# A chunked delta-rule kernel: the inverse's base level made by GpSimd in two operations, and state sums and level copies in another order on VectorE

## The chip, the cores and the metric

The kernel runs on one core of one Trainium2 chip. The time is the device time of one execution in microseconds (us), and of several executions the median is given. The engines are named as in the profile: PE is TensorE, DVE VectorE, ACT ScalarE, POOL GpSimd, SP SyncE. Each has its own queue of instructions, worked off in order, and they meet only at semaphores.

## The reference, cut to what matters

Three layers follow each other. The first is a linear attention with a delta rule over 32 heads, 768 steps and 48 features; the second and the third are two feed-forward layers on the 3072 tokens (a gated one, and one with 8 experts).

```python
k_n = k / (norm(k) + 1e-6)
for t in range(S):                                   # S = 768, state 48 x 48 per head
    y[t]  = q[t] @ state
    state = state + beta[t] * outer(k_n[t], v[t] - state.T @ k_n[t])
```

Only the first layer is touched by the change.

## The kernel before, in words

**Tiling.** The 768 steps are cut into 12 chunks of 64, and the function `iterations` writes a body of instructions 12 times (passes n = 0 to 11). The 32 heads are laid out as 16 columns of two heads (64 partitions each), and these in two halves h = 0 and 1 of eight columns, so a tile of one half is 128 partitions x 8 blocks of 64, 512 elements. Within a chunk the steps depend on each other through a triangular 64 x 64 system, whose inverse is built by doubling: a base level with 2 x 2 blocks, then levels of 4, 8, 16, 32 and 64 (`NL` = 5), and one Newton step in higher precision.

**One pass.** Pass n builds the inverse of chunk n, finishes chunk n - 1 (right side, solution, state, output: the functions `rhs`, `chain_*`, `state`, `y_copy`), and prepares chunk n + 1 (`gram` on PE, `matrix` on DVE, which makes the matrix `nA` and the masked query products; `high` on ACT and `low` on POOL, which split `nA` in a 16-bit high and low part for PE). The last two passes also hold pieces of the second layer, taken out of a generator with `next(late)`.

**A level of the doubling** for one half goes round three engines: PE multiplies (`level_p`, line 458, into `vps`), DVE writes the masked result over the level before (`grow`, a predicated copy, line 381), PE multiplies again (`level_t`, line 454), and ACT copies the product from PSUM (`tt_copy`, line 284, and `t_copy`, line 287) for the next `level_p`. On the first two levels DVE makes the transposed copy itself (`turn`, line 386). The halves alternate.

**The base level** is made by `start` on DVE: a predicated copy of `nA` into `T0` under the mask of the 2 x 2 blocks (line 374; `T0` holds the unit matrix elsewhere from the start), and a transposition into `V` (line 376). After the last level PE computes the residue of the Newton step (`newton_e`, lines 497 and 500), DVE copies it (`residue`, line 391), and PE goes on with `chain_ks` (line 514), `newton_c` (line 454 with `E`), the first `level_p` of the next pass and the next `gram` (line 468).

**The scale factors** of chunk n + 2 go the way POOL squares and partly sums (`square`, lines 209 and 214), DVE sums (`square_sums`, line 353), ACT root (`root`, line 275), DVE adds and inverts (`inverse`, lines 358 and 360), POOL multiplies (`coefs` lines 119 and 121, `scales` line 222). POOL also scales the right side (`weigh`, line 238), on which `chain_u` on PE (line 523) waits, and the values (line 225).

The order on each engine is written out by hand in its body. On DVE it was, in passes 1 to 9: `rhs` and `grow` of level 1 for both halves, `matrix(n+1, 0)` twice, two rounds of `turn` and `grow`, `matrix(n+1, 1)` for both column groups q, `grow(3, 0)`, `state(0)`, `grow(3, 1)`, `state(1)`, `square_sums`, `start(n+1, 0)`, `grow(4, 0)`, `grow(4, 1)`, `start(n+1, 1)`, `inverse`, `residue` twice. No planner or cost model sets it.

Of the kernel before, what the change touches and what calls it, by code (L numbers as in the profile page):

```python
# [22 lines left out]
C = 64  # L23
# [23 lines left out]
def attention(nc, ctx, k_tok, v_tok, beta_tok, k_feat, q_feat, consts, x_dram, gps, vps, ops, y_cp):  # L47
# [61 lines left out]
    def left(n, k): return n + k < NCH  # L109
# [92 lines left out]
    def gpsimd(pool, late):  # L202
        def clear(h, par):
            pool.memset(HL[h][par][:].bitcast(F32), 0.0).then_inc(hl_clear, 1)
        def square(n, b, rnd):

            pool.wait_ge(k_in[b], rnd * 48 + 48)
            if not I(n, 1): pool.wait_ge(kss_done, n)
            pool.tensor_tensor(ksq[:], kraw[:, b], kraw[:, b], ALU.mult).then_inc(ksq_done, 1)
            if not I(n, 1):  # L210
                for step in range(2):
                    half = D >> step + 1
                    pool.wait_ge(ksq_done, 3 * n - 1 + step)
                    pool.tensor_tensor(ksq[:, :, 0:half], ksq[:, :, 0:half], ksq[:, :, half:2*half], ALU.add).then_inc(ksq_done, 1)
        def scales(n, b):

            if I(n, 1): pool.wait_ge(const_in, 16)
            pool.wait_ge(coef_done, n + 1)
            if not I(n, 1): pool.wait_ge(lo_done[1], n * 2)
            for h in range(2):  # L220
                if not I(n, 1): pool.wait_ge(a_done[h], n * 2)
                pool.tensor_tensor(CM[h][:], coef[:, b, units(h)].unsqueeze(2).to_broadcast([128, HP, C]), lower.unsqueeze(1).to_broadcast([128, HP, C]), ALU.mult).then_inc(cm_done, 1)
        def values(n, b, rnd):
            pool.wait_ge(v_in[b], rnd * 32 + 32)
            pool.tensor_tensor(vraw[:, b], vraw[:, b], norm[:, n % 2].unsqueeze(2).to_broadcast([128, NP, D]), ALU.mult).then_inc(vn_done, 1)
        def low(n, par, h):

            pool.wait_ge(hi_done[h], (n + 1) * 2)
            for g in range(2):
                if g == 1: pool.wait_ge(lo_done[h], n * 2 + 1)  # L230
                elif h == 1: pool.wait_ge(lo_done[0], n * 2 + 2)
                elif left(n, 1): pool.wait_ge(ksq_done, 3 * n + 4)
                else: pool.wait_ge(vn_done, n + 1)
                pool.tensor_tensor(HL[h][par][rows[g], 1, :, g], nA[h][rows[g]], HL[h][par][rows[g], 0, :, g], ALU.subtract).then_inc(lo_done[h], 1)  # L234
        def weigh(m, b, h):
            if h == 0: pool.wait_ge(lo_done[1], min(NCH, m + 2) * 2)
            pool.wait_ge(r_done[h], m + 1)
            pool.tensor_tensor(R[h][:], R[h][:], coef[:, b, units(h)].unsqueeze(2).to_broadcast([128, HP, D]), ALU.mult).then_inc(rs_done, 1)
        for h in range(2): clear(h, 0)
        square(0, 0, 0)  # L240
        for h in range(2): clear(h, 1)
        scales(0, 0)
        square(1, 1, 0)
        for h in range(2): low(0, 0, h)
        pool.wait_ge(lo_done[1], 2)
        coefs(pool, 1, 1)
        scales(1, 1)
        for h in range(2):
            pool.memset(US[h][:, 0], 0.0).then_inc(us_clear, 1)
        values(0, 0, 0)  # L250
        values(1, 1, 0)
        for h in range(2):
            pool.memset(US[h][:, 1:NBUF, 1], 0.0).then_inc(us_clear, 1)
        def body(n, b, rnd, par):
            if not I(n, 1):
                for h in range(2): weigh(n - 1, (b - 1) % NBUF, h)
                if left(n, 1): values(n + 1, *at(b, rnd, 1))
            if left(n, 2): square(n + 2, *at(b, rnd, 2))
            if left(n, 1):
                for h in range(2): low(n + 1, 1 - par, h)  # L260
            if left(n, 2):
                pool.wait_ge(lo_done[1], n * 2 + 4)
                coefs(pool, n + 2, at(b, rnd, 2)[0])
                scales(n + 2, at(b, rnd, 2)[0])
        iterations(pool, body)
        next(late)
        for h in range(2): weigh(NCH - 1, (NCH - 1) % NBUF, h)

    def scalar(act, late):
        def preset(part):  # L270
            act.activation(part, eye64.unsqueeze(1).to_broadcast([128, HP, C]), ACT.Copy).then_inc(v_preset, 1)
        def root(n):

            act.wait_ge(kss_done, n + 1)
            act.activation(knorm[:], kss[:], ACT.Sqrt).then_inc(root_done, 1)
# [38 lines left out]
        def body(n, b, rnd, par):  # L314
            m, bm = n - 1, (b - 1) % NBUF
            chain = not I(n, 1); more = left(n, 1)
            for h in range(2):
                if chain: solution(m, h)
            for h in range(2): tt_copy(n, 0, h)
            if not more: next(late)  # L320
            if chain: u_copy(m, bm, 0)
            tt_copy(n, 1, 0)
            tt_copy(n, 1, 1)
            if chain: u_copy(m, bm, 1)
            if more: high(n + 1, 1 - par, 0)
            else: next(late)
            for h in range(2):
                tt_copy(n, 2, h); t_copy(n, 2, h)
            if more: high(n + 1, 1 - par, 1)
            else: next(late)  # L330
            for h in range(2):
                tt_copy(n, 3, h); t_copy(n, 3, h)
            if left(n, 2): root(n + 2)
            tt_copy(n, 4, 0); t_copy(n, 4, 0)
            tt_copy(n, 4, 1)
            if chain: y_copy(m, 0)
            t_copy(n, 4, 1)
            if chain: y_copy(m, 1)
        iterations(act, body)
        next(late)  # L340
# [6 lines left out]
    def vector(dve, late):  # L347
# [21 lines left out]
                dve.tensor_tensor(KQ[rows[g], b, g, 1, ug], wide[rows[g], q, :, 1], upper[rows[g]].unsqueeze(1).to_broadcast([C, HQ, C]), ALU.mult).then_inc(bank_read[q], 1)  # L369
        def start(n, h):  # L370

            dve.wait_ge(a_done[h], n * 2 + 2)
            if I(n, 1): dve.wait_ge(v_preset, 2)
            dve.copy_predicated(T0[h][:], mask(0), nA[h][:]).then_inc(v0_done[h], 1)
            dve.wait_ge(v0_done[h], n + 1)
            dve.transpose(V[h][:, 0], T0[h][:]).then_inc(t0_done, 1)
        def grow(n, l, h):

# [31 lines left out]
        def body(n, b, rnd, par):  # L410
# [9 lines left out]
                for q in range(2): matrix(n + 1, nb, 0, q)  # L420
            for h in range(2):
                turn(n, 0, h)
                grow(n, 1, h)
            if not chain:
                for q in range(2): matrix(1, nb, 0, q)
            for h in range(2):
                turn(n, 1, h)
                grow(n, 2, h)
            for q in range(2):
                if more: matrix(n + 1, nb, 1, q)  # L430
                else: next(late)
            if chain and I(n, 2): dve.wait_ge(us_clear, 4)
            for h in range(2):
                grow(n, 3, h)
                if chain: state(m, bm, h)
            if not more: next(late)
            if left(n, 2): square_sums(n + 2)
            if more: start(n + 1, 0)
            for h in range(2): grow(n, 4, h)
            if more: start(n + 1, 1)  # L440
            if left(n, 2): inverse(n + 2)
            for h in range(2): residue(n, h)
        iterations(dve, body)
# [889 lines left out]
```

## Time and profile before

| what | us |
|---|---|
| median of 3 runs | 1101.29 |
| lowest and highest run | 1094.86, 1104.49 |
| the profiled execution's own time | 1098.1 |
| its span in the trace | 1096.2 |

| engine | busy us | share of the span |
|---|---|---|
| PE | 1037.0 | 95% |
| DVE | 597.5 | 55% |
| POOL | 433.2 | 40% |
| ACT | 420.2 | 38% |

The shares are means over stages with different limits. The first layer's twelve passes lie in the first 323 us of the span; the rest is the two feed-forward layers. In a row of the timeline, an instruction's duration can overlap the next one's start by some hundredths of a microsecond, so the distance between two starts is the cost of an instruction in a row of them.

### The profile page before, as it was taken

What the parts mean: (1) busy time and instruction counts of PE and PEld (TensorE: products, weight loads), DVE (VectorE), ACT (ScalarE), POOL (GpSimd) and SP (SyncE); (2) the same over time, 40 slices, a digit from 0 to 9 for tenths busy, and PEclk for the clock granted to TensorE, in tenths of its full rate; (3) what the DMA queues carried; (4) which work ended last, traced back from release to release, by engine and by line L of the source; (5) the groups of instructions that cost most, each with busy time, mean ns of one, the idle gap of its engine ahead of it and who ended that gap; (6) DMA issues with size and microseconds to landing.
All of it is one profiled execution on the core that took longest, in us unless ns stands there. A gap on an engine that the chain in (4) does not pass through costs nothing.

```text
span 1096.2 us, 28781 instructions
## 1 busy us (share of the span) xinstructions
PE 1037.0 (95%) x12430; PEld 925.4 (84%) x12430; DVE 597.5 (55%) x1092; ACT 420.2 (38%) x705; POOL 433.2 (40%) x394
## 2 busy tenths in 40 slices
PE   5989998989889999999999999999989999999996
PEld 4878887878878888888888888887979999999995
DVE  7899888989825526235245245253533445444521
ACT  4666665666445422213223213222232334323310
POOL 8755555554322421422422413424243435344421
PEclk9999999999889999999999999999989999999998
DMA  8232333333404203100000000000053443344101
GB/s 201 69 91 77 87 97 87 84 99 91 146 17 139 80 8 144 30 29 8 23 29 8 22 29 1 1 30 1 22 198 106 154 162 108 87 137 161 54 16 28
DMA packets 41830, 81.11 MB, mean 74 GB/s; under 512 B 9455, under 2 KB 29695, under 8 KB 41688
## 3 DMA queue, kind: packets, MB, share of 16 engines
q1 hardware_dynamic: 36840, 68.62, 21.1%
q0 software_dynamic: 4864, 10.65, 3.5%
q8 instruction: 98, 1.61, 0.7%
q14 instruction: 28, 0.23, 0.1%
HBM read 65.07 MB, written 15.58 MB: 74 GB/s over the span
## 4 chain that ended last, share of the span: by engine, by line
PE 81%; DVE 11%; issue 3%; POOL 1%; DMA 1%; ACT 0%; SPq 0%; POOLq 0%; DVEq 0%; ACTq 0%
PE gps L1127 14%; PE vps L1127 13%; PE ops L1143 12%; PE ops L1229 12%; PE vps L1240 12%; DVE V L381 3%; PE gps L468 2%; DVE KQ L369 2%; PE vps L454 2%; PE ops L1164 2%; DVE US L402 2%; PE ops L514 2%; PE vps L458 2%; PE ops L454 1%; PE gps L1170 1%
## 5 line engine op out<-in xcount | busy, mean ns | idle before, releaser
L834 POOL TENSOR_TENSOR hl<-hf,hh 128x512 fp32r<-128x512 f32 x62 | 81.1, 1308 | 260.7 <-ACT hh L912 260.7
L1127 PE MATMUL gps<-XT,WG 128*128 128x512 f32 x648 | 163.9, 397 | 2.9 <-POOL XT L823 2.9
L1127 PE MATMUL vps<-XT,WG 128*128 128x512 f32 x648 | 158.9, 389 | 0.0
L1127 PEld LDWEIGHTS vps<-XT,WG 128*128 128x128 f32 x648 | 121.6, 188 | 25.3
L1127 PEld LDWEIGHTS gps<-XT,WG 128*128 128x128 f32 x648 | 120.2, 189 | 26.5 <-POOL XT L823 3.0
L1049 DVE TENSOR_TENSOR gs<-gps,sig 128x512 f32<-128x512 f32 x72 | 49.8, 691 | 151.3 <-ACT sig L905 151.3
L1108 DVE SCALAR_TENSOR_TENSOR h2l<-vps,h2h 128x480 fp32r<-128x480 f32 x64 | 42.1, 657 | 110.7 <-ACT h2h L943 110.7
L284 ACT ACTIVATE Tt<-vps 128x512 f16<-128x512 f32 x120 | 71.7, 598 | 79.4 <-PE vps L454 78.6
L1143 PE MATMUL ops<-WO,hh 128*128 128x400 f32 x480 | 97.6, 345 | 0.0
L943 ACT ACTIVATE h2h<-vps 128x480 fp32r<-128x480 f32 x64 | 36.5, 570 | 154.0 <-PE vps L1240 153.9
L1143 PEld LDWEIGHTS ops<-WO,hh 128*128 128x128 f32 x480 | 88.1, 188 | 5.0 <-POOL hl L834 0.3
L912 ACT ACTIVATE hh<-hf 128x512 fp32r<-128x512 f32 x62 | 39.2, 632 | 135.4 <-DVE hf L1053 135.4
L905 ACT ACTIVATE sig<-gps 128x512 f32<-128x512 f32 x72 | 43.0, 598 | 125.3 <-PE gps L1127 125.3
L1229 PE MATMUL ops<-W2h,h2h 128*120 128x384 f32 x256 | 86.7, 339 | 0.0
L1229 PE MATMUL ops<-W2h,h2l 128*120 128x384 f32 x256 | 86.4, 337 | 0.0
L381 DVE CAST_PREDICATED V<-cst,vps 128x512 f16<-128x512 uint32 x120 | 80.1, 675 | 11.4 <-PE vps L458 9.8
L1229 PE MATMUL ops<-W2l,h2h 128*120 128x384 f32 x256 | 86.2, 337 | 0.0
L234 POOL TENSOR_TENSOR HL<-nA,HL 64x512 f16<-64x512 f32 x48 | 55.9, 1164 | 57.2 <-ACT HL L281 54.9
L1053 DVE TENSOR_TENSOR hf<-vps,gs 128x512 f32<-128x512 f32 x72 | 49.8, 692 | 52.3 <-PE vps L1127 49.8
L1240 PE MATMUL vps<-X2h,W2h 128*128 128x480 f32 x192 | 74.1, 386 | 0.5 <-POOL X2l L854 0.5
L1240 PE MATMUL vps<-X2h,W2l 128*128 128x480 f32 x192 | 73.5, 383 | 0.0
L1240 PE MATMUL vps<-X2l,W2h 128*128 128x480 f32 x192 | 73.0, 380 | 0.0
(182 smaller groups left out, 2078.2 us busy)
## 6 DMA issues: line engine op xcount, KB each, us to landing
raw<-in_w_experts SPq DMA_DIRECT2D x32, 768.0 KB, 6.4
kvraw<-in_k SPq DMA_DIRECT2D x24, 192.0 KB, 2.5
kvraw<-in_v SPq DMA_DIRECT2D x24, 192.0 KB, 2.5
x<-Y SPq DMA_DIRECT2D x48, 96.0 KB, 2.3
xr<-x SPq DMA_DIRECT2D x24, 192.0 KB, 2.4
KQ<-in_k_feat SPq DMA_DIRECT2D x22, 192.0 KB, 3.0
KQ<-in_q_feat SPq DMA_DIRECT2D x22, 192.0 KB, 3.7
x<-yo SPq DMA_DIRECT2D x5, 768.0 KB, 3.7
```

The source lines that it names most:

```text
L234: pool.tensor_tensor(HL[h][par][rows[g], 1, :, g], nA[h][rows[g]], HL[h][par][rows[g], 0, :, g], ALU.subtract).then_inc(lo_done[h], 1)
L284: act.activation(Tt[h][:], pb[h], ACT.Copy).then_inc(tt_cp[h], 1)
L381: dve.copy_predicated(V[h][:, l + 1], mask(l + 1), pb[h]).then_inc(v_done[h], 1)
L834: pool.tensor_tensor(low(n), hf[:, f % 2], high(n), ALU.subtract).then_inc(hl_done, 1)
L905: act.activation(sig[:, f % 2], gps[:, f % 2], ACT.Sigmoid).then_inc(sigmoid_done, 1)
L1049: dve.tensor_tensor(gs[:], gps[:, f % 2], sig[:, f % 2], ALU.mult).then_inc(gs_done, 1)
L1053: dve.tensor_tensor(hf[:, f % 2], vps[:, f % 2], gs[:], ALU.mult).then_inc(h_done, 1)
L1108: dve.scalar_tensor_tensor(h2l[:, place2(n, f)], vps[:, f % 2, 0:TW], 0.0, h2h[:, place2(n, f)], ALU.max, ALU.subtract).then_inc(hl2_done, 1)
L1127: mm = pe.matmul(out, WG[:, f // 4, 2 * lo + which, k*512+(f%4)*128:k*512+(f%4+1)*128], X[:, par, k], start=(k == 0 and i == 0), stop=(k = ...
L1143: mm = pe.matmul(ops[:, t, 0:DL], A[:, f % 2, t*128:(t+1)*128], WO[:, f, lo], start=(f == 0 and i == 0), stop=(f == FT - 1 and i == 2))
L1229: mm = pe.matmul(ops[0:TP, j, 0:DM], Hm[:, place2(n, f), j*TP:(j+1)*TP], W[par][:, KT*F2+f*DM:KT*F2+(f+1)*DM], start=(f == 0 and i == 0), ...
L1240: mm = pe.matmul(vps[:, f % 2, 0:TW], W[par][:, k*F2+f*128:k*F2+(f+1)*128], X[:, par, k], start=(k == 0 and i == 0), stop=(k == KT-1 and i ...
```

## The change

GpSimd gets a new function `base`, which makes `T0` in two operations: `nA` times the mask of the 2 x 2 blocks (a table of floats, repeated over the eight blocks), and then the unit matrix added, in place, in 16 bits. VectorE's predicated copy stays for chunk 0 alone. On POOL the order becomes `low(0)`, `base(0)`, `base(1)`, `low(1)`. On DVE the state sums, `matrix(n+1, 1, q=1)`, `square_sums` and both `start` change places, on ACT `high(n+1, 1)` goes behind the copies of level 3 and `root` behind the last `t_copy`. In pass 0 the first `matrix` goes ahead of the second level.

```diff
+        def base(n, h):
+            pool.wait_ge(a_done[h], n * 2 + 2)
+            pool.wait_ge(tt_mm[h], (n - 1) * NL + 1)
+            pool.tensor_tensor(T0[h][:], nA[h][:], cst[:, 3*C:4*C].unsqueeze(1).to_broadcast([128, HP, C]), ALU.mult).then_inc(v0_done[h], 1)
+            pool.wait_ge(v0_done[h], n * 2)
+            pool.tensor_tensor(T0[h][:], T0[h][:], eye64.unsqueeze(1).to_broadcast([128, HP, C]), ALU.add).then_inc(v0_done[h], 1)
...
-                for h in range(2): low(n + 1, 1 - par, h)
+                low(n + 1, 1 - par, 0)
+                pool.wait_ge(lo_done[0], n * 2 + 4)
+                for h in range(2): base(n + 1, h)
+                pool.wait_ge(v0_done[1], n * 2 + 3)
+                low(n + 1, 1 - par, 1)
...
-            if more: high(n + 1, 1 - par, 1)
-            else: next(late)
+            if not more: next(late)
             for h in range(2):
                 tt_copy(n, 3, h); t_copy(n, 3, h)
-            if left(n, 2): root(n + 2)
+            if more: high(n + 1, 1 - par, 1)
             tt_copy(n, 4, 0); t_copy(n, 4, 0)
             tt_copy(n, 4, 1)
             if chain: y_copy(m, 0)
             t_copy(n, 4, 1)
+            if left(n, 2): root(n + 2)
             if chain: y_copy(m, 1)
...
-            dve.wait_ge(a_done[h], n * 2 + 2)
-            if I(n, 1): dve.wait_ge(v_preset, 2)
-            dve.copy_predicated(T0[h][:], mask(0), nA[h][:]).then_inc(v0_done[h], 1)
-            dve.wait_ge(v0_done[h], n + 1)
+            if I(n, 1):
+                dve.wait_ge(a_done[h], 2)
+                dve.wait_ge(v_preset, 2)
+                dve.copy_predicated(T0[h][:], mask(0), nA[h][:]).then_inc(v0_done[h], 1)
+            dve.wait_ge(v0_done[h], 2 * n + 1)
             dve.transpose(V[h][:, 0], T0[h][:]).then_inc(t0_done, 1)
...
                 turn(n, 0, h)
+                if not chain and h == 0: matrix(1, nb, 0, 0)
                 grow(n, 1, h)
-            if not chain:
-                for q in range(2): matrix(1, nb, 0, q)
+            if not chain: matrix(1, nb, 0, 1)
...
-            for q in range(2):
-                if more: matrix(n + 1, nb, 1, q)
-                else: next(late)
+            if more: matrix(n + 1, nb, 1, 0)
+            else: next(late)
             if chain and I(n, 2): dve.wait_ge(us_clear, 4)
-            for h in range(2):
-                grow(n, 3, h)
-                if chain: state(m, bm, h)
+            if chain: state(m, bm, 0)
+            for h in range(2): grow(n, 3, h)
+            if more: matrix(n + 1, nb, 1, 1)
+            else: next(late)
+            if chain: state(m, bm, 1)
             if not more: next(late)
+            for h in range(2): grow(n, 4, h)
             if left(n, 2): square_sums(n + 2)
-            if more: start(n + 1, 0)
-            for h in range(2): grow(n, 4, h)
-            if more: start(n + 1, 1)
+            if more:
+                for h in range(2): start(n + 1, h)
             if left(n, 2): inverse(n + 2)
             for h in range(2): residue(n, h)
```

## Rows read from the trace of the kernel before

**Rows 1.** Busy time by stretch: from:to, length, each engine's busy us, PE's clock.

```profile
0.00:41.60 41.60, 27.90 (x548) 24.55 (x549) 32.48 (x63) 23.12 (x43) 33.64 (x39) 1.00 0.65 158
136.60:160.30 23.70, 21.55 (x726) 19.33 (x726) 21.47 (x42) 15.21 (x29) 13.19 (x15) 1.00 0.36 89
281.70:323.20 41.50, 37.18 (x854) 34.62 (x854) 23.83 (x44) 20.04 (x37) 14.04 (x10) 0.84 0.33 95
323.20:1096.00 772.80, 755.70 (x3810) 673.35 (x3810) 326.96 (x578) 225.07 (x337) 258.08 (x212) 0.99 0.20 64
```

**Rows 2.** DVE by line, 41.6 to 281.7 us: count, busy, mean ns, idle before.

```profile
L374 DVE CAST_PREDICATED T<-cst,nA 128x512 f16<-128x512 uint32 x20 | 14.6, 731 | 0.0
...
L391 DVE CAST_PREDICATED E<-cst,vps 128x512 f16<-128x512 uint32 x20 | 13.7, 691 | 6.5 <-PE vps L500 6.5
```

**Rows 3.** DVE's timeline in the sixth pass: start us, duration us, instruction, idle before.

```profile
139.45 0.42 DVE L367 TENSOR_TENSOR nA<-gps,CM 128x256 f32<-128x256 f32 x1 [0.27 <-PE gps L468]
...
147.45 0.42 DVE L367 TENSOR_TENSOR nA<-gps,CM 128x256 f32<-128x256 f32 x1
...
149.92 0.69 DVE L381 CAST_PREDICATED V<-cst,vps 128x512 f16<-128x512 uint32 x1
...
151.71 0.67 DVE L381 CAST_PREDICATED V<-cst,vps 128x512 f16<-128x512 uint32 x1
...
153.47 0.34 DVE L353 TENSOR_REDUCE kss<-ksq 128x16 f32<-128x192 f32 x1
153.74 0.68 DVE L374 CAST_PREDICATED T<-cst,nA 128x512 f16<-128x512 uint32 x1
...
155.08 1.25 DVE L381 CAST_PREDICATED V<-cst,vps 128x512 f16<-128x512 uint32 x2
156.25 0.68 DVE L374 CAST_PREDICATED T<-cst,nA 128x512 f16<-128x512 uint32 x1
...
157.60 0.13 DVE L358 TENSOR_SCALAR norm<-knorm 128x16 f32<-128x16 f32 x1
...
158.50 1.37 DVE L391 CAST_PREDICATED E<-cst,vps 128x512 f16<-128x512 uint32 x2 [0.48 <-PE vps L500]
```

**Rows 4.** PE's timeline in the same pass.

```profile
150.11 0.41 PE L458 MATMUL vps<-Tt,HL 128*128 128x64 f16 x8
...
156.39 0.44 PE L454 MATMUL vps<-V,T 64*64 64x64 f16 x16
...
159.08 0.96 PE L514 MATMUL ops<-US,KQ 48*64 48x48 f32 x26
159.83 0.22 PE L454 MATMUL ops<-E,T 64*64 64x64 f16 x2
```

**Rows 5.** ACT's timeline in the same pass.

```profile
154.12 0.22 ACT L275 ACTIVATE knorm<-kss 128x16 f32<-128x16 f32 x1
156.27 0.60 ACT L284 ACTIVATE Tt<-vps 128x512 f16<-128x512 f32 x1 [1.94 <-PE vps L454]
...
158.57 0.53 ACT L299 ACTIVATE Y<-ops 128x384 f32<-128x384 f32 x1
```

**Rows 6.** POOL's timeline in the same pass.

```profile
147.94 2.38 POOL L234 TENSOR_TENSOR HL<-nA,HL 64x512 f16<-64x512 f32 x2 [3.87 <-ACT HL L281]
...
158.76 2.04 POOL L222 TENSOR_TENSOR CM<-coef,cst 128x512 f32<-128x512 f32 x2
```

**Rows 7.** Line 834 on POOL, whole trace: ns minimum/median/maximum.

```profile
L834 POOL TENSOR_TENSOR hl<-hf,hh x62: 1269/1290/2336, 332.9 to 723.2; 128x512 fp32r<-128x512 f32 x62
```

**Rows 8.** POOL's timeline in the first 41.6 us.

```profile
5.76 1.83 POOL L204 MEMSET HL<- 128x1024 f32 x2
...
32.49 5.40 POOL L234 TENSOR_TENSOR HL<-nA,HL 64x512 f16<-64x512 f32 x4
```

**Rows 9.** DVE's timeline in the first 41.6 us.

```profile
7.09 0.54 DVE L358 TENSOR_SCALAR norm<-knorm 128x16 f32<-128x16 f32 x1 [0.28 <-ACT knorm L275]
...
37.95 0.69 DVE L374 CAST_PREDICATED T<-cst,nA 128x512 f16<-128x512 uint32 x1
```

## The prediction

> **What bounds the kernel now.** I read the page's shares first, then the busy times by stretch, then the waits and one pass on every engine's timeline. PE's 95% of the span says little about the change: the stretch behind 323.2 us, 772.8 us of the span, is PE's [rows 1], and the change touches nothing in it. The twelve passes in front of it are another matter. In the sixth pass DVE is busy 21.47 of 23.70 us, PE 21.55, POOL 13.19 and ACT 15.21 [rows 1]: two engines near full, so the order in which they hand over decides. DVE's line of idle times shows where: of its idle time in ten passes the largest single piece with one cause is 6.5 us ahead of the residue's copy, waiting for PE [rows 2].
>
> The timeline makes two parts of a pass. From the first `matrix` (139.45) to the last `grow` (starts up to 156.25) DVE runs practically without a hole: **DVE's part** [rows 3]. Behind it, PE needs `level_t`, an output product, the residue, `chain_ks` (159.08), `newton_c` (159.83) and the next `gram` in one chain: **PE's part**; DVE waits 0.48 us for it at 158.50 [rows 3, 4]. What is taken off DVE helps only in DVE's part; in PE's part there is a hole that can hide some DVE work.
>
> **The change part by part**, in the sixth pass's times.
>
> *Taken out of DVE's part.* `square_sums` costs 0.27 (153.47 to 153.74), and `start(0)` with its transposition 1.34 (153.74 to 155.08) [rows 3]. Both leave: 1.61 us. They come back behind the last `grow` as sum (0.27) and two transpositions (about 0.65 each), where `start(1)` (156.25 to 157.60, 1.35) stood before: 1.6 instead of 1.35, in PE's part.
>
> *Moved inside DVE's part.* Two `matrix` halves cost 2.47 (147.45 to 149.92), 1.24 each; a `grow` and a `state` together 1.79 (149.92 to 151.71), and two `grow` 1.17 (155.08 to 156.25) [rows 3]. The new order is: matrix half to 148.7, `state(0)` to 149.8, `grow(3,0)` to 150.4. `grow(3,1)` needs PE's product at 150.11, ready 150.55 [rows 4]: a new wait of 0.1. Then 151.2, second matrix half 152.4, `state(1)` 153.5, both `grow` of level 4 to 154.75. Between two levels of one half there are now some 3 us of other DVE work, and one trip over PE and ACT takes about 2 (the last `grow` ends near 156.3, the residue is there at 158.50 after such a trip [rows 3]), so no level waits. DVE's part is shorter by 1.5.
>
> *PE's part.* The last `level_t` starts at 154.9 instead of 156.39, so `newton_c` could start 3.44 later, at 158.33 [rows 4]. It waits for DVE's copy of the residue, and in front of that copy DVE now has `inverse`, which waits for ACT's `root`. `root` was long done at 154.12; now it is behind the last `t_copy`. ACT started its first copy of level 4 at 156.27 and the one in root's new place at 158.57, 2.30 later [rows 5]. From 154.8: root 157.1 to 157.35, `inverse` 157.4 to 157.75 (0.13 and 0.25), the first half of the copies 0.66 more: 158.4. That is 0.1 behind PE. Gain so far 1.4 a pass. `high(1)` now lies in ACT's queue between the level-3 copies, which can begin at 151.0 behind `grow(3,0)` and its product, and that level-4 copy: six operations of about 0.6 [rows 5] end at 154.6, just in time.
>
> *Added to POOL.* Four operations on 128x512 per pass that no row shows. The cheapest near row is 1.02 for a product with two repeated operands (2.04 for two), the dearest 1.29 for two full 32-bit operands; `low` with one 16-bit operand takes 1.15 [rows 6, 7]. I take 1.15, since both new operations have one repeated table and 16-bit output; ends 1.02 and 1.29. `low(0)` starts at 147.94, when ACT releases it, as before, and takes 2.39. The four take 4.6 and some 0.3 of gaps, so `T0` of half 1 is there at 155.1; its transposition comes at about 155.6, so it is hidden. `low(1)` ends at 157.6 (157.1 to 158.15 for the ends). Queued behind it are `coefs` and `scales` (2.04 [rows 6]), which wait for `inverse` at 157.75 anyway; they end near 160.5, and the next `matrix` needs them at 161.7. POOL's busy time becomes 13.19 + 4.6 = 17.8 of 22.4.
>
> *A collision.* `inverse` starts with a tensor_scalar that takes 0.13 alone. At 7.09 it took 0.54, and ended at 7.63, when POOL's memsets (5.76 to 7.59) were over [rows 3, 8, 9]: it waited for POOL. In the new order it comes at 157.4, and `low(1)` runs until 157.6. So 0.1 more is lost, with the dearest POOL price 0.65, with the cheapest nothing. The removed line 374 had such meetings too: four `low` operations took 5.40 where twice 2.39 would be 4.8 [rows 6, 8], and its mean is 731 ns against 680 [rows 2, 3]; they go, worth at most 0.1 a pass, which I leave out. The Trainium skill, SBUF — State Buffer, section "Who interferes with whom", says that a VectorE instruction in a two-port mode, tensor_scalar among them, and a GpSimd instruction block each other for the whole instruction; the 0.54 agrees with that, and by it alone, with `low(1)` unluckily placed, up to one `low` operation would be lost each pass.
>
> *First and last passes.* In pass 0 the earlier `matrix` frees PE's next product, worth up to 1.5. But POOL is late there: `low(0)` starts at 32.49 [rows 8], so `base(1)` ends at 32.5 + 2.4 + 4.6 + 0.2 = 39.7, and DVE had half 1's base level in hand at 37.95 [rows 9]. 1.75 later, of which the passes' slack takes most: I count zero, ends 1.5 gained and 1.0 lost. Pass 10 has no sums or roots: 1.34 - 0.1 = 1.2. Pass 11 is filled with PE work of the second layer (0.84 of the clock in that stretch [rows 1]); DVE's moved pieces are behind it: zero.
>
> **Sum:** 9 x 1.3 + 1.2 + 0 = 12.9 us. Against the profiled execution, 1098.1 becomes 1085.2. That execution lies 3.2 below the median of three; I put the gain on the median: **1088**.
>
> **The rivals.**
> 1. *The new wait eats it.* DVE stands at `inverse`, for `root` and POOL, while PE waits for the residue. For it: only 0.1 to 0.2 of air at three places (ACT before level 4, root, `low(1)`). Against it: each is late by little. With the dearest POOL price a pass gains 0.75, in all 9 x 0.75 + 1.2 - 1.0 = 7: 1094. If the three add up to 1.4 late, nothing is left: 1101.
> 2. *POOL becomes the bound, slower.* Place: `low(1)`'s end. The residue's copy could start as late as 158.5 + 0.66 = 159.15 before without holding PE (its end 159.17 met a PE that came at 159.83 [rows 3, 4]), so the point is POOL operations of 153.0 + 4x + 0.25 = 159.15, x = 1.48 us. For it: `low` operations that meet DVE's line 374 are longer, some 0.5 over four [rows 8], and line 834 has one of 2.34 [rows 7]. Against: 2 of the 3 nearest prices are below 1.2, and line 374 is gone. With 1.75 for each, a pass loses 4 x 0.27 = 1.1, in all 10 and 2 in pass 0: 1113. The Trainium skill, GPSIMD Engine Reference, section "Engine selection", sends two-operand elementwise work to VectorE because GpSimd is about half as fast; the rows agree (0.68 on DVE against 2.3 for the pair), and what that costs is this case.
> 3. *More than forecast.* No loss in PE's part, and pass 0 gains: 9 x 1.6 + 1.3 + 1.5 = 17.2: 1084.
> 4. *PE is the bound in all of the pass*, so that shorter DVE work only turns to waits ahead of `grow`: no change, 1101. PE's 21.55 of 23.70 speaks for it, DVE's unbroken row against it.
>
> **How the numbers follow.** The forecast (10 to 16 gained) 0.50; rival 1 0.26, of it 0.18 with 5 to 10 gained; rival 2 0.09; rival 3 0.06; rival 4 0.09. The range takes in rival 3 with some room for a median of few runs, rival 1's gaining part and reaches no change at its edge, with rival 2 and half of the cases that gain nothing left out: 1081 to 1101. What a measurement of this kernel can tell from no change is about 1%, 11 us. Over 1% faster is rival 3 and most of the forecast (0.42): 0.48. Over 1% slower is nearly all of rival 2: 0.08. Within 1%: 0.44.
>
> **What would show it.** In the changed trace: passes of about 22.4 us; no line 374 behind 20 us; the two `grow` of level 4 back to back some 1.5 us earlier after the first `matrix`; the new operations on POOL at 1.0 to 1.3 us each; the idle time ahead of DVE's line 391 gone, a short one ahead of line 358, or 358 longer than 0.13. Wrong would be: passes of 23.7; POOL's `low(1)` ending behind DVE's `inverse` by more than 1 us; new idle time ahead of line 381 or ahead of PE's `newton_c`.

## The result, and the profile after

The changed kernel takes 1094.75 us (median of 19 runs, 1089.69 to 1108.25), the kernel before 1101.38 (19 runs on the same chip). The ratio is 0.9948, with a 95% interval of 0.9929 to 0.9967: a gain of some 5.7 us, 6.6 by the medians, where the prediction had 13. (Two of its 19 runs, over 1.5% above its fastest, are slow ones, which the ratio leaves out and the median does not.) The time lies inside the range given, and the sign is the one forecast; the size is half.

The profiled execution has a span of 1089.5 us instead of 1096.2. The passes, taken from one first `rhs` on DVE to the next, are the natural units. The clean passes are the shortest of passes 1 to 9, in the kernel before and in the second trace four within 0.02 us of each other:

| stretch | before | after | after, second trace |
|---|---|---|---|
| pass 0, up to its end | 41.60 | 42.36 | 42.54 |
| passes 1 to 10 | 240.1 | 232.7 | 231.9 |
| their clean passes | 23.55 | 22.65 | 22.64 |
| pass 11 | 34.9 | 34.4 | 36.1 |
| from there to the second layer's first product | 6.6 | 6.6 | 6.6 |
| the rest | 773.0 | 773.4 | 773.3 |

So the change is at work where it was expected. A clean pass gains 0.9 us (23.55 less 22.65), where the pass forecast, 22.4, meant 1.15, and pass 0 loses 0.8. The sum counted 1.3, since it took its pass at 23.70. In passes 1 to 9 the two traces gain 5.1 and 5.4 us where the sum had 11.7, and in pass 10 they gain 2.2 and 2.8 where it had 1.2. Busy time by stretch in the changed kernel (columns as in [rows 1]), the rows of pass 1, pass 5 and pass 11:

```profile
42.36:66.23 23.87, 23.00 (x725) 20.81 (x726) 20.31 (x40) 15.20 (x29) 18.64 (x21) 0.93 0.29 73
...
135.40:158.61 23.21, 22.14 (x726) 19.85 (x726) 19.70 (x39) 15.20 (x29) 17.81 (x19) 1.00 0.35 89
...
275.09:309.48 34.39, 32.27 (x745) 30.02 (x746) 21.41 (x38) 16.43 (x30) 8.52 (x4) 0.85 0.38 111
```

Against [rows 1] DVE is down from 21.47 to 19.70 us of a pass and POOL up from 13.19 to 17.81, as worked out. In pass 1 the granted clock of PE is 0.93, and its busy time is 23.00 for the same instructions; before it was 1.00 and 21.76.

Who waited for whom between 41 and 280 us of the changed kernel (engine and line, releaser: total us, times, longest; 2.1 of PE's 2.7 us are the end of pass 0):

```profile
DVE norm L369 <- ACT knorm L286: 13.1, 9, 1.8
PE ops L467 <- DVE E L403: 2.7, 2, 2.1
```

DVE by line from 40 to 280 us of the changed kernel (columns as in [rows 2]):

```profile
L393 DVE CAST_PREDICATED V<-cst,vps 128x512 f16<-128x512 uint32 x103 | 69.6, 679 | 8.2 <-PE vps L471 6.7
L388 DVE STREAM_TRANSPOSE V<-T 128x512 f16<-128x512 f16 x21 | 14.2, 695 | 2.9 <-POOL T L241 2.9
L403 DVE CAST_PREDICATED E<-cst,vps 128x512 f16<-128x512 uint32 x22 | 13.6, 657 | 0.7 <-PE vps L513 0.7
L369 DVE TENSOR_SCALAR norm<-knorm 128x16 f32<-128x16 f32 x10 | 3.2, 322 | 13.1 <-ACT knorm L286 13.1
```

Here the lines are those of the changed kernel: 369 is the sum in `inverse` (358 before), 403 the residue's copy (391 before). The 6.5 us that DVE waited for PE ahead of the residue [rows 2] are 0.7 now. In their place DVE stands 13.1 us ahead of `inverse`, and the sum itself takes 322 ns in the mean, where it took 132 before. PE's waits for DVE fell from 15.1 to 1.2 us in passes 1 to 10.

A clean pass of the second trace of the changed kernel (the run `e1_after_again` below) shows the chain. DVE's timeline, from the first `matrix` (139.50) over the `grow` pair of level 4 (153.02) to the residue's copy (158.16):

```profile
139.50 0.42 DVE L378 TENSOR_TENSOR nA<-gps,CM 128x256 f32<-128x256 f32 x1 [0.26 <-PE gps L481]
...
153.02 1.27 DVE L393 CAST_PREDICATED V<-cst,vps 128x512 f16<-128x512 uint32 x2
154.21 0.34 DVE L364 TENSOR_REDUCE kss<-ksq 128x16 f32<-128x192 f32 x1
154.48 0.69 DVE L388 STREAM_TRANSPOSE V<-T 128x512 f16<-128x512 f16 x1
155.49 0.71 DVE L388 STREAM_TRANSPOSE V<-T 128x512 f16<-128x512 f16 x1 [0.33 <-POOL T L241]
157.12 0.84 DVE L369 TENSOR_SCALAR norm<-knorm 128x16 f32<-128x16 f32 x1 [0.91 <-ACT knorm L286]
157.99 0.25 DVE L371 RECIPROCAL kinv<-norm 128x16 f32<-128x16 f32 x1
158.16 1.22 DVE L403 CAST_PREDICATED E<-cst,vps 128x512 f16<-128x512 uint32 x2
```

POOL's timeline of the same stretch:

```profile
148.00 2.38 POOL L234 TENSOR_TENSOR HL<-nA,HL 64x512 f16<-64x512 f32 x2 [3.43 <-ACT HL L292]
150.47 1.28 POOL L239 TENSOR_TENSOR T<-nA,cst 128x512 f16<-128x512 f32 x1
151.82 1.16 POOL L241 TENSOR_TENSOR T<-T,cst 128x512 f16<-128x512 f16 x1
152.94 1.28 POOL L239 TENSOR_TENSOR T<-nA,cst 128x512 f16<-128x512 f32 x1
154.30 1.16 POOL L241 TENSOR_TENSOR T<-T,cst 128x512 f16<-128x512 f16 x1
155.54 2.38 POOL L234 TENSOR_TENSOR HL<-nA,HL 64x512 f16<-64x512 f32 x2
```

And PE's:

```profile
157.38 1.14 PE L527 MATMUL ops<-US,KQ 48*64 48x48 f32 x32
158.84 0.44 PE L467 MATMUL ops<-E,T 64*64 64x64 f16 x16 [0.33 <-DVE E L403]
```

`low(1)` runs from 155.54 to 157.92. The sum of `inverse` starts at 157.12, when the root is there, and ends at 157.96, when `low(1)` is over: 0.84 us for 16 elements a partition. This is a wait at no semaphore, so the engines meet in one more place than the description ahead of the prediction names. The residue's copy starts behind it at 158.16, and PE's `newton_c` at 158.84, 1.46 behind `chain_ks` at 157.38, where 0.75 was the distance before [rows 4]. That is 0.7 us of PE's chain in this pass. The Trainium skill, SBUF — State Buffer, section "Who interferes with whom", says of such a pair that the one that comes second is blocked for the whole of the other; that the sum ends 0.04 behind `low(1)`, 0.84 instead of 0.13, agrees.

Pass 0 of the changed kernel, on DVE:

```profile
35.82 0.34 DVE L364 TENSOR_REDUCE kss<-ksq 128x16 f32<-128x192 f32 x1
37.33 0.71 DVE L388 STREAM_TRANSPOSE V<-T 128x512 f16<-128x512 f16 x1 [1.16 <-POOL T L241]
39.80 0.71 DVE L388 STREAM_TRANSPOSE V<-T 128x512 f16<-128x512 f16 x1 [1.76 <-POOL T L241]
40.43 0.59 DVE L369 TENSOR_SCALAR norm<-knorm 128x16 f32<-128x16 f32 x1
```

PE's timeline there:

```profile
38.64 1.14 PE L527 MATMUL ops<-US,KQ 48*64 48x48 f32 x32
41.91 0.44 PE L467 MATMUL ops<-E,T 64*64 64x64 f16 x16 [2.14 <-DVE E L403]
```

And the busy time by stretch (columns as in [rows 1]; the figure behind POOL's count is PE's granted clock):

```profile
38.00:42.00 4.00, 1.86 (x55) 1.60 (x55) 2.21 (x6) 0.47 (x2) 3.77 (x4) 1.00 0.13 37
42.00:46.00 4.00, 4.00 (x112) 3.78 (x114) 2.75 (x5) 1.19 (x2) 3.77 (x7) 0.72 0.22 54
46.00:50.00 4.00, 4.00 (x108) 3.67 (x104) 3.39 (x8) 2.08 (x4) 3.92 (x4) 0.85 0.19 54
```

DVE waits 1.16 and 1.76 us for POOL's base level, PE stands idle for 2.14 us ahead of `newton_c`. It is busy for 1.86 of the 4 us from 38 on, and then works at 0.72 and 0.85 of its full 2.4 GHz, so in part at 1.2 GHz, for the next 8 us.

### The profile page after: what moved, and what is told of

Same layout as the page of the kernel before. It is cut to its first block, busy times and chain, and to the rows that moved or that the text cites. A ratio compares the mean times of both kernels' runs of the same rounds, so it can differ in the third digit from the quotient of the medians.

```text
span 1089.5 us, 28825 instructions
## 1 busy us (share of the span) xinstructions
PE 1039.6 (95%) x12430; PEld 927.9 (85%) x12430; DVE 579.6 (53%) x1070; ACT 420.5 (39%) x705; POOL 484.7 (44%) x438
## 4 chain that ended last, share of the span: by engine, by line
PE 87%; POOL 3%; issue 3%; ACT 2%; DVE 2%; DMA 2%; SPq 1%; POOLq 0%; DVEq 0%; ACTq 0%
PE gps L1140 14%; PE vps L1140 14%; PE ops L1156 12%; PE ops L1242 12%; PE vps L1253 12%; PE vps L471 3%; PE ops L553 3%; PE vps L467 3%; PE gps L481 3%; PE ops L1177 2%; PE ops L527 2%; PE ops L467 2%; PE ops L536 2%; PE ops L544 1%; PE gps L1183 1%
## 5 line engine op out<-in xcount | busy, mean ns | idle before, releaser
L1140 PEld LDWEIGHTS vps<-XT,WG 128*128 128x128 f32 x648 | 121.6, 188 | 25.3
L1140 PEld LDWEIGHTS gps<-XT,WG 128*128 128x128 f32 x648 | 120.2, 189 | 26.5 <-POOL XT L836 3.0
L234 POOL TENSOR_TENSOR HL<-nA,HL 64x512 f16<-64x512 f32 x48 | 55.3, 1153 | 45.9 <-ACT HL L292 42.4
```

The lines of the kernel that those rows point to most:

```text
L1140: mm = pe.matmul(out, WG[:, f // 4, 2 * lo + which, k*512+(f%4)*128:k*512+(f%4+1)*128], X[:, par, k], start=(k == 0 and i == 0), stop=(k = ...
```

## The experiments

Each ran against the kernel before on its own chip, 1 to 4 on one and 5 to 12 on another; the changed kernel was not run on the second, so across the two the ratios are compared and not the medians. Where a trace is read by passes, the table stands at the end of this section. Times of one kernel spread by 3 to 15 us from run to run, so the passes of a trace tell the small steps better than the medians do; but there is one trace of each.

**1. The changed kernel once more.** No edit.

> The changed kernel unchanged, as the measure for the other kernels on this chip. Every theory: 0.9929 to 0.9967 of the kernel before, about 6.6 us less.

Measured: 1095.65 us against 1098.70, ratio 0.9964 (0.9937 to 0.9990). The same gain within the intervals.

**2. The residue ahead of the inversion.**

```diff
-            if left(n, 2): inverse(n + 2)
-            for h in range(2): residue(n, h)
+            residue(n, 0)
+            if left(n, 2): inverse(n + 2)
+            residue(n, 1)
```

> The changed kernel, but DVE copies the first half's residue ahead of the inversion of the norms, which waits for ACT's root. Theory R (the root behind the last copy makes PE wait at newton_c, 158.16 where 157.85 would be the start, 0.3 us a pass in passes 1 to 9): the idle time ahead of line 369 (13.1 us in nine passes) shrinks to under 2 us, PE's newton_c starts 0.75 behind chain_ks, and the time falls by 2 to 4 us against the changed kernel. Rival S (PE's own chain and its stalls without a releaser set the pass, the wait of DVE is hidden): within 1 us of the changed kernel though the idle time is gone. Rival P (POOL too late): the scale products then come later, matrix waits for them, and the time rises.

Measured: 1090.68, ratio 0.9935 (0.9914 to 0.9956), 5 us under the changed kernel by the medians; the intervals just overlap. In the trace passes 1 to 10 take 228.4 instead of 231.9 to 232.7, the best ones 22.3 to 22.5, and DVE waits for PE ahead of `rhs`, so PE's chain sets the pass. Most of it is pass 1, 21.7 instead of 23.9 and 25.0, at the full clock; passes 2 to 9 take 184.4 instead of 186.2 and 184.9. So theory R is right on the place, and its 2 to 4 us are not shown for the steady passes. In one of them:

```profile
153.32 0.69 DVE L403 CAST_PREDICATED E<-cst,vps 128x512 f16<-128x512 uint32 x1 [0.88 <-PE vps L514]
153.93 0.28 DVE L369 TENSOR_SCALAR norm<-knorm 128x16 f32<-128x16 f32 x1
...
155.35 0.55 DVE L409 TENSOR_TENSOR R<-kvraw,ops 128x384 f32<-128x384 f32 x1 [0.31 <-PE ops L528]
```

**3. Chunk 1's base level left on DVE.** POOL's `base` only from n = 1 on.

```diff
-                for h in range(2): base(n + 1, h)
+                if n > 0:
+                    for h in range(2): base(n + 1, h)
...
-            if I(n, 1):
+            if n < 2:
                 dve.copy_predicated(T0[h][:], mask(0), nA[h][:]).then_inc(v0_done[h], 1)
```

> The changed kernel, but chunk 1's base level is made on DVE as before; POOL makes it from chunk 2 on. Theory F (POOL is late in pass 0; DVE waits 1.16 and 1.76 us for the base level, PE idles, and in pass 1 its granted clock is 0.93): pass 0 ends about 2 us earlier, pass 1 runs at the full clock, together 2 to 3.5 us less than the changed kernel. Rival: the waits of pass 0 are slack that pass 1 takes up, under 0.5 us.

Measured: 1087.04, ratio 0.9881 (0.9842 to 0.9921). Pass 0 ends at 41.1 instead of 42.4 to 42.5, and pass 1 takes 22.66 at a clock of 1.00 instead of 23.87 and 24.95 at 0.93 and 0.88. That is 2.5 to 3.7 us, as theory F expects, and the other passes are as in the changed kernel (22.65). By the medians it is 8.6 us under the changed kernel, more than its trace explains; its six runs spread from 1081 to 1097. The stretch where the clock had fallen:

```profile
38.00:42.00 4.00, 3.50 (x109) 3.12 (x105) 3.93 (x8) 1.46 (x4) 3.30 (x6) 1.00 0.20 68
42.00:46.00 4.00, 4.00 (x144) 3.63 (x142) 3.36 (x9) 1.79 (x3) 4.00 (x5) 1.00 0.19 53
```

**4. and 12. The new order alone.** The base level stays DVE's predicated copy, in front of each transposition behind the last level; POOL's queue is that of the kernel before.

```diff
-        def base(n, h):
...
-                for h in range(2): base(n + 1, h)
...
-            if I(n, 1):
-                dve.wait_ge(a_done[h], 2)
-                dve.wait_ge(v_preset, 2)
-                dve.copy_predicated(T0[h][:], mask(0), nA[h][:]).then_inc(v0_done[h], 1)
-            dve.wait_ge(v0_done[h], 2 * n + 1)
+            dve.wait_ge(a_done[h], n * 2 + 2)
+            if I(n, 1): dve.wait_ge(v_preset, 2)
+            dve.copy_predicated(T0[h][:], mask(0), nA[h][:]).then_inc(v0_done[h], 1)
+            dve.wait_ge(v0_done[h], n + 1)
```

> The new order on DVE and ACT, but the base level stays a predicated copy on DVE, in front of each transposition behind the last level. Theory R says the hole behind the last level has 1.5 us of waiting for the root in it, so two copies of 0.71 fit in there nearly whole: a gain close to the changed kernel's own, -4 to -8 us, and no loss in pass 0. Rival G (the gain comes from work taken off DVE): 0.7 us and more a pass is lost again, so the time is within 2 us of the kernel before or slower.

> The new order with the base level left on DVE, once more, as the measure for the two repairs on this chip and for the worth of GpSimd's two operations. If the base level on GpSimd is a loss, 0.984 to 0.991 of the kernel before again. If the earlier measurement was chance, 0.993 to 0.997.

Measured: 1088.03, ratio 0.9874 (0.9830 to 0.9919), and the second time 1087.05, 0.9884 (0.9851 to 0.9917). The upper ends lie below the lower ends of the changed kernel's two intervals, 0.9929 and 0.9937. So the order without GpSimd's operations is the faster kernel: by 0.9% against the changed kernel on the same chip, by 0.6 to 0.7% against its first measurement. In its two traces pass 0 ends at 40.2 and 40.0, 2.2 before the changed kernel's, and pass 1 takes 22.46 at the full clock instead of 23.9 and 25.0: 3.6 to 5.0 us together. The best passes take 22.45, but passes 2 to 9 take 184.3 and 186.0, as in the changed kernel. DVE in a pass of 22.53:

```profile
195.25 0.68 DVE L374 CAST_PREDICATED T<-cst,nA 128x512 f16<-128x512 uint32 x1
195.96 0.71 DVE L376 STREAM_TRANSPOSE V<-T 128x512 f16<-128x512 f16 x1
196.60 0.90 DVE L374 CAST_PREDICATED T<-cst,nA 128x512 f16<-128x512 uint32 x1
197.53 0.71 DVE L376 STREAM_TRANSPOSE V<-T 128x512 f16<-128x512 f16 x1
198.28 0.26 DVE L358 TENSOR_SCALAR norm<-knorm 128x16 f32<-128x16 f32 x1
```

The two copies stand where the changed kernel's DVE waits for POOL and for the root. In this pass they fill the hole and `newton_c` is not late. In passes 1 to 9 together `newton_c` starts 1.16 and 1.33 us behind `chain_ks` in the mean, against 0.99 and 1.18 in the changed kernel: it is about as late with the copies as without them.

**5. GpSimd's base level alone.** DVE and ACT in the order of the kernel before, POOL and `start` as in the changed kernel.

```diff
-                for h in range(2): low(n + 1, 1 - par, h)
+                low(n + 1, 1 - par, 0)
+                pool.wait_ge(lo_done[0], n * 2 + 4)
+                for h in range(2): base(n + 1, h)
+                pool.wait_ge(v0_done[1], n * 2 + 3)
+                low(n + 1, 1 - par, 1)
```

> Only the base level on POOL, with DVE's and ACT's order as in the kernel before (root early, one transposition ahead of the level-4 copies, one behind). DVE's part loses only one predicated copy (0.7 us a pass): theory O (the gain of the full change comes mostly from the order) expects 1 to 4 us less than before, since base(1) may be late for the transposition in pass 0. Rival G (the gain comes from the work taken off DVE): as fast as the changed kernel or faster, -6 us or more.

Measured: 1095.84, ratio 0.9959 (0.9930 to 0.9987). Pass 0 ends at 43.7, 2.1 later than before; the best passes take 22.7 to 22.9. The ratio is the changed kernel's own within the intervals, so the times of 5 alone don't choose between theory O and rival G; 4 does. The best passes do: the freed copy alone is worth 0.7 to 0.8 us, the order alone 1.1, and both together 0.9. They do not add up, since both empty the same queue.

**6. One more product on POOL in each base.**

```diff
             pool.wait_ge(tt_mm[h], (n - 1) * NL + 1)
+            pool.tensor_tensor(T0[h][:], nA[h][:], cst[:, 3*C:4*C].unsqueeze(1).to_broadcast([128, HP, C]), ALU.mult).then_inc(t0_extra[h], 1)
+            pool.wait_ge(t0_extra[h], n)
```

> The changed kernel with one more product of 1.27 us in each base, thrown away: 2.5 us more for POOL in each pass. If POOL has slack (theory R: low(1) ends at 157.07, about 0.65 us ahead of the inverted norms), 1.9 us of these arrive at the inversion by way of the blocked tensor_scalar and of the scale products: 0.5 to 1.5 us a pass slower than the changed kernel, 5 to 15 us in all. Rival P (POOL is already the bound): all 2.5 a pass, 25 us and more. Rival N (POOL is far from the bound): under 2 us.

Measured: 1119.81, ratio 1.0181 (1.0143 to 1.0218), 24 us above the changed kernel. Three passes at the full clock take 24.10: 1.46 more for 2.55 us of work, at the upper end of theory R's figure for a pass, while the 24 in all are near rival P's. The other seven take 25.3 to 28.8 at granted clocks of 0.76 to 0.93. So POOL had about 1 us of slack in a pass. Passes 1 to 10 are 25 us longer than in the changed kernel: ten times 1.46 is 14.6, and some 10 more lie in the passes at the lower clock, which none of the expectations had.

**7. and 8. 16 matmuls less on PE ahead of the last level,** in the changed kernel and in the one before. That part of the output is not computed.

```diff
-            if chain: chain_y(m, bm, 1, 0)
```

> The changed kernel without the first part of chain_y of half 1, 16 matmuls and 0.6 us on PE just ahead of the last level: a part of the output is not computed, so its time tells only where PE binds. Theory B (in the changed kernel PE is the bound there): 0.4 to 0.9 us a pass less than the changed kernel, 5 to 9 us in all. Rival D (DVE still sets the last level): under 2 us.

> The kernel before without the same 16 matmuls, the same part of the output not computed. There PE waited 0.69 us for DVE right behind them, so theory B expects nearly nothing, 0 to 2 us less than the kernel before. If PE was the bound already (rival 4 of the prediction), it gains as much as the changed kernel does by it, 5 us or more.

Measured: 1091.89, 0.9911 (0.9879 to 0.9944), and 1102.22, 1.0025 (1.0001 to 1.0050). Before it gains nothing, as expected. In the changed kernel the clean passes stay at 22.62 to 22.64, and PE's waits for DVE rise from 1.2 to 7.0 us; passes 1 to 10 take 232.8, as in the changed kernel, of them passes 2 to 9 183.2 instead of 186.2 and 184.9. The 4 us by the medians lie between rival D and theory B. In the clean passes theory B falls: PE does not bind them there. DVE's timeline in a pass of the changed kernel without the matmuls says what does:

```profile
133.46 0.72 DVE L369 TENSOR_SCALAR norm<-knorm 128x16 f32<-128x16 f32 x1 [1.03 <-ACT knorm L286]
134.21 0.25 DVE L371 RECIPROCAL kinv<-norm 128x16 f32<-128x16 f32 x1
```

The sum ends with POOL's `low(1)` (131.76 and 2.38, so 134.14), in the same place of the pass whether PE is earlier or not.

**9. The order alone, with the residue first.** Edits 4 and 2 together.

> The new order with the base level left on DVE, and the first half's residue copied ahead of the inversion. Theory C (a steady pass is PE's chain from the last level over residue, newton_c and gram, once DVE's copy of the residue is not late): steady passes of 22.3 to 22.4 us against 22.5 of the order alone, 1 to 2 us less than it, 12 to 15 us less than the kernel before. Rival: with two more copies in the hole DVE itself is late for the residue, and nothing is gained over the order alone.

Measured: 1086.26, ratio 0.9898 (0.9863 to 0.9932), with the lowest span of all traces, 1079.5. Passes 1 to 10 take 227.6, against 228.6 and 231.9 of the order alone; by the medians, 1.8 and 0.8 us under it, which is no difference that these runs can tell.

**10. Both repairs of the changed kernel.** Edits 3 and 2 together.

> The changed kernel with chunk 1's base level on DVE and the first half's residue ahead of the inversion: both repairs. If they add, 0.9935 and 0.9881 against 0.9964 give about 11 to 14 us less than the kernel before, steady passes of 22.4. If GpSimd's base level is worth anything beside the order, this is faster than the order with the residue first on DVE; theory C expects the two within 2 us of each other.

Measured: 1090.30, ratio 0.9907 (0.9877 to 0.9937). Its passes 1 to 10 are the shortest of all, 226.0, and its pass 11 one of the longest, 40.0. Whether GpSimd's base level is worth anything once both losses are mended stays open: 1.7 us for it in passes 1 to 10 of one trace, 4.0 against it in the medians (the intervals of the ratios overlap).

**11. Without the addition in `inverse`.** ACT writes the root where the sum stood; the 1e-6 is left out.

```diff
-            act.activation(knorm[:], kss[:], ACT.Sqrt).then_inc(root_done, 1)
+            if n >= 2: act.wait_ge(vn_done, n - 1)
+            act.activation(norm[:, n % 2], kss[:], ACT.Sqrt).then_inc(root_done, 1)
...
-            dve.tensor_scalar(norm[:, n % 2], knorm[:], 1e-6, None, ALU.add).then_inc(scale_step, 1)
-            dve.wait_ge(scale_step, 3 * n + 1)
-            dve.reciprocal(kinv[:], norm[:, n % 2]).then_inc(scale_step, 1)
+            dve.reciprocal(kinv[:], norm[:, n % 2]).then_inc(scale_step, 2)
```

> The changed kernel without the addition of 1e-6 to the norms: ACT writes the root where the sum stood, and DVE only inverts it. Theory L (the tensor_scalar is held by POOL's low(1): 0.84 instead of 0.13 in a steady pass): the inversion follows the root at once, the residue's copy starts 0.8 us earlier, newton_c waits 0.7 less, steady passes of 22.2 to 22.4, 2 to 4 us less than the changed kernel. Rival W (the wait is for the root alone, the long duration beside low(1) is chance): under 1 us less, the reciprocal is as long as the tensor_scalar was.

Measured: 1092.10, ratio 0.9932 (0.9908 to 0.9956); best passes 22.14, passes 1 to 10 in 229.2. DVE's timeline in one pass:

```profile
154.33 0.25 DVE L369 RECIPROCAL kinv<-norm 128x16 f32<-128x16 f32 x1 [1.19 <-ACT norm L287]
154.50 1.22 DVE L401 CAST_PREDICATED E<-cst,vps 128x512 f16<-128x512 uint32 x2
```

POOL's there:

```profile
152.47 2.39 POOL L234 TENSOR_TENSOR HL<-nA,HL 64x512 f16<-64x512 f32 x2
```

The reciprocal starts at 154.33 and takes its 0.25 while `low(1)` runs until 154.86: it isn't held, the sum was. The residue's copy then starts 20.93 behind the pass's start instead of 21.50, and a clean pass is 0.5 shorter, of which the addition's own 0.13 is a part. Theory L holds in the trace; the 3.5 us by the medians lie within overlapping intervals.

| kernel | pass 0 ends | pass 1 | passes 2 to 9 | passes 1 to 10 | pass 11 | clock in pass 11 |
|---|---|---|---|---|---|---|
| before | 41.6 | 24.3 | 190.9 | 240.1 | 34.9 | 0.80 |
| changed, first trace | 42.4 | 23.9 | 186.2 | 232.7 | 34.4 | 0.85 |
| changed, second trace | 42.5 | 25.0 | 184.9 | 231.9 | 36.1 | 0.76 |
| 2 residue first | 41.8 | 21.7 | 184.4 | 228.4 | 34.4 | 0.80 |
| 3 chunk 1 on DVE | 41.1 | 22.7 | 184.1 | 229.6 | 41.9 | 0.67 |
| 4 order alone | 40.2 | 22.5 | 184.3 | 228.6 | 41.0 | 0.67 |
| 12 order alone | 40.0 | 22.5 | 186.0 | 231.9 | 38.2 | 0.78 |
| 5 GpSimd alone | 43.7 | 22.7 | 188.7 | 237.8 | 41.8 | 0.67 |
| 6 one more product | 45.5 | 26.5 | 204.9 | 257.2 | 38.1 | 0.73 |
| 7 changed, less on PE | 42.5 | 25.2 | 183.2 | 232.8 | 35.0 | 0.76 |
| 8 before, less on PE | 40.9 | 24.3 | 189.9 | 240.8 | 35.1 | 0.76 |
| 9 order, residue first | 39.9 | 22.0 | 183.5 | 227.6 | 32.0 | 0.89 |
| 10 both repairs | 39.9 | 21.8 | 181.7 | 226.0 | 40.0 | 0.70 |
| 11 no addition | 41.4 | 23.9 | 183.0 | 229.2 | 40.3 | 0.70 |

## Why the prediction was half right

**DVE's part, 1.5 shorter: right, and a little small.** From the first `matrix` to the `grow` pair of level 4 it was 15.63 us (139.45 to 155.08 [rows 3]) and is 14.08 in the changed kernel's pass 5 (138.68 to 152.76). In the clean passes it falls by 2.0, from 15.50, here in pass 4 of the kernel before, to 13.52 (139.50 to 153.02 above):

```profile
115.88 0.42 DVE L367 TENSOR_TENSOR nA<-gps,CM 128x256 f32<-128x256 f32 x1 [0.26 <-PE gps L468]
...
131.38 1.25 DVE L381 CAST_PREDICATED V<-cst,vps 128x512 f16<-128x512 uint32 x2
```

**The wait of `grow(3, 1)`, 0.1: under by up to 0.35.** It is nothing in the clean pass of the second trace and 0.45 in pass 5 of the first, where PE stands 0.37 us without a releaser. Such stops sum to 6.5 us in the ten passes before and to 9.5 and 5.6 in the two traces of the changed kernel, so they blur the single passes, and these traces don't show them to be an effect of the change.

**PE's part: the step that failed, in its size.** The text let PE follow the `grow` pair as before and added 0.1 for the root and "0.1 more" for the collision of `inverse` with `low(1)`. Before, `newton_c` starts 4.75 us behind the pair (155.08 to 159.83) in eight of passes 1 to 9; in the changed kernel the median of these passes is 5.82 in both traces (153.02 to 158.84 above). So 1.07 us a pass are lost here where 0.2 was taken, and a clean pass gains 2.0 less 1.07, which is 0.9, and not 1.3.

In the clean pass 0.71 of the 1.07 are `newton_c` coming later behind `chain_ks`, held by the collision; in the other 0.36 PE reaches `chain_ks` itself later behind the pair (4.36 instead of 4.00), and no run takes that apart. The collision is larger than forecast from two sides. `low(1)` ends at 157.92 and not 157.6: POOL's product is 1.28 us, at the dear end of the bounds, and the addition 1.16, together 4.88 where 4.6 was taken. And the sum stands ready at 157.12 and not 157.4, since DVE and ACT came earlier than forecast, while `low(0)`, released by ACT, started at 148.00 as forecast and POOL's row did not move with them. Four experiments agree that the end of `low(1)` sets the clean pass: 11 takes the collision away (22.64 falls to 22.14), 2 goes round it (22.4), 6 puts `low(1)` later and the pass grows by 1.46, and 7 takes work off PE ahead of it and the pass stays.

The passes that meet the collision in full are not the rule. In passes 1 to 9 the sum took 0.35 us or more in six passes of the second trace (median of all its executions 0.56) and in two of the first (0.23). In most of the others PE itself is late: it starts the last level up to 1.44 us behind the `grow` pair instead of 0.71. What holds it there the runs do not show.

**Pass 0, counted as zero: wrong by 2 to 3.3 us.** The lateness of POOL was there (half 1's base level forecast for 39.7, its transposition starts at 39.80), but it isn't swallowed by slack. It reaches PE as an idle stretch of 2.14 us; pass 0 ends 0.8 and 0.9 later than before, and pass 1, at the lower clock, takes 1.2 and 2.3 more than a clean pass. Experiment 3 gives it back. No step of the working asked what an idle PE does to its clock.

**Pass 10** gained 1.0 to 1.6 more than its 1.2, which hides a part of these losses in the total. In the kernel before it took 24.87, with 1.3 us more than a clean pass ahead of the residue; why is open, and that it helped the total is luck. One reading was wrong and carries nothing: DVE's largest idle time with one cause was not the 6.5 us ahead of the residue but 7.4 us ahead of `rhs` (line 397), also for PE.

**The rivals.** Rival 1 is what happened: two of its three places (`inverse` behind the root, `low(1)`) were late, and its figure for a partial loss, 7 us gained and 1094, is what was measured, though its condition, the dearest price for all four operations, was not met. It had 0.26, and the forecast 0.50, on a difference of 0.1 to 0.2 us in the air between POOL and DVE; with unknown prices on exactly these operations the two should have stood level. Rival 2, the slower side, needed 1.48 us for each operation and got 1.28 and 1.16; experiment 6 shows that it stood 1 us of POOL time away (its 1113 comes to 1114 by its own terms). Rival 3 had no loss in PE's part and a gain in pass 0, and neither came. Rival 4, PE as the bound in all of the pass, is not it, by the gain itself and by experiments 7 and 8. Of the three classes by size, the one within 1% (0.44) came true and not the one over 1% faster (0.48).

**What the sum got wrong in kind.** It credited the change with the whole 1.34 us of `start(0)`, half of which is the copy given to GpSimd. Experiments 4 and 12 leave that copy on DVE and are faster. The order alone gives a clean pass all that the full change gives it: it moves the sum and `start` from DVE's part to behind the last level, and there the predicated copy costs nothing that shows in passes 2 to 9, since DVE waits there anyway (13.1 us in nine passes). What making `T0` on GpSimd adds to it is 4.88 us in front of `low(1)` and the late passes 0 and 1. The prediction named the hole in PE's part, filled 1.6 us of it, and didn't ask how much more it would hold.

## What to carry to other kernels

Split a change into its order and its offload, and price the offload in the new order: an operation that already stands in a hole is worth nothing when it is moved, and its new engine pays for it. Where an engine's first pass is loaded with setup work, keep moved work out of that pass: being late once also cost the clock of the pass behind. And where a tiny VectorE operation is the gate of a chain (16 elements a partition, 0.13 us), look at what GpSimd is doing at that moment, for the operation can wait until GpSimd's instruction has ended.

## What the runs showed of the hardware that was not expected

- The tensor_scalar of 16 elements a partition waits for a running GpSimd operation (0.84 us), the reciprocal of the same tile does not (0.25 us beside a running `low(1)`).
- The clock: behind 2.14 us of idle PE it was granted 0.72 and 0.85 in the next two stretches of 4 us; in experiment 3, where PE idled 0.49 us there, it stayed at 1.00. With two operations more on POOL, worth 1.46 us a pass at the full clock, seven of ten passes ran at 0.76 to 0.93, and the kernel took 24 us more, of which the 1.46 a pass are 14.6.
- Pass 11 took 32.0 to 41.9 us in the traces of these kernels, whose PE work there is the same, at granted clocks from 0.89 down to 0.67. It runs at the full clock for its first 8 us and then falls to about half of it, PE being busy without a gap from there on (in experiments 7 and 8 also in all of the 4 us before). In experiment 3 seven stretches of 4 us in a row stand at 0.50 to 0.55, in the kernel before three, in experiment 9 one at 0.57. How early a kernel reaches the pass does not order them (265.8 us: 40.0; 267.6: 32.0; 281.5: 41.8; 281.7: 34.9). What does is not settled, and the spread is as large as all that was measured here.
- The mean granted clock of every run is on record, and it goes with the time: between runs of one kernel, 0.01 less goes with some 7 us more. It is 0.982 in the mean for the kernel before, 0.980 and 0.978 for the changed one, 0.984 and 0.983 for the order alone. At an equal clock, by a line of one slope through the runs that the ratios count (an estimate from their times and clocks), the changed kernel gains 5.5 and 7.0 us, the order alone 11.4 and 11.0, and experiments 9 and 10, which differ in GpSimd's base level, 11.4 and 11.6. Each of these is good to about 1 us. So the lead of the order alone is more than clock, and the 4.0 us between 9 and 10 by the medians need not be.
